# Early choice spread over several mix stages, routing buffers in spent columns of xT, gate operations and weight parts in another order around the slots

### What does this kernel compute?

```python
def _moe_ref(x, mu_k, mu_r, w_k, w_v, w_r):
    x_prev = np.concatenate([np.zeros((B, 1, D), dtype=np.float32), x[:, :-1, :]], axis=1)
    xk = mu_k * x + (1.0 - mu_k) * x_prev
    xr = mu_r * x + (1.0 - mu_r) * x_prev
    k = np.maximum(xk @ w_k, 0.0)
    v = k * k @ w_v
    r = 1.0 / (1.0 + np.exp(-(xr @ w_r)))
    return (r * v).astype(np.float32)

def _moe2_ref(x, w_gate, w_local, w1, w2):       # B, S, D, E, F = 4, 576, 512, 8, 1024
    logits = np.einsum('bsd,de->bse', x, w_gate)
    local_gate = 1.0 / (1.0 + np.exp(-np.einsum('bsd,de->bse', x, w_local).squeeze(-1)))
    for b in range(B):
        prev_e = -1
        for s in range(S):
            fresh_e = int(np.argmax(logits[b, s]))
            if s == 0 or local_gate[b, s] < 0.5:
                e = fresh_e
            else:
                e = prev_e if prev_e >= 0 else fresh_e
            prev_e = e
            ls = logits[b, s] - logits[b, s].max()
            p = np.exp(ls)
            p /= p.sum() + 1e-09
            h = np.maximum(x[b, s] @ w1[e], 0.0)
            out[b, s] = p[e] * (h @ w2[e])
```

### What does the change do?

- The steps of the early choice keep their work but stand at other places: TensorE turns the keeps after the first chunk of the v phase instead of in the r phase, and the steps behind it come some chunks later each; VectorE does the runs between inputs of the next group, and the inputs of its r phase after the first x2. Five dot products of the group of three tiles stay there instead of thirteen; the others go to the group of two.
- In the last group the rows of the first early tile are turned into another PSUM bank, before the first x2 instead of behind it, and VectorE and ScalarE follow; two weight parts of expert 0 come before the first x2 instead of four, and two parts of the second set of weights are loaded before the last two stores of x2.
- The routing buffers move out of the second half of we_hi into columns of xT that are spent. VectorE makes part 0 of the second set of weights ahead of the last logits, part 1 where part 0 was, and parts 2 and 3 before it reads the sums of the gates.
- In the final choice the operations on the gates come behind the one-hot matrices of the slots instead of between the steps toward them; find_slots stands three chunks earlier; the slots are read before the table is made.
- TensorE: sum_gates comes behind the wait for the table, with 18 idle turns ahead of it and 9 behind it, and 9 instead of 4 behind turn_rows (`IDLE_TURNS` is 36). GpSimd begins its two parts of the second set of weights only when VectorE has made four of its own.

```diff
-FILL = {4: (5, 6, 6, 0), 3: (6, 7, 0)}
+FILL = {4: (5, 6, 6, 0), 3: (0, 5, 0)}
...
-        routing = ExitStack()
-        sb("below_routing", [P, (EXP_CHUNKS + EXP_CHUNKS // 4) * D], to=routing)
...
+        def spent_piece(c):
+
+            piece = ExitStack()
+            if c:
+                sb(f"below_piece{c}", [P, (1 + TOK) * (c - 1) + 4 * D], to=piece)
+            return piece
...
+        piece = spent_piece(1)
+        by_slot = sb("by_slot", [P, NT, P], BF16, to=piece)
...
+        sb("below_by_slot_early", [P, (4 * EXP_CHUNKS - 3) * D // 2], to=piece)
+        by_slot_early = [sb("by_slot_early0", [P, GT, P], BF16, to=piece)]
...
 
-            store(first_tile(GROUPS - 1), 0)
-            for j in range(PARTS // 2):
-                sp.wait_ge(we_lo_ready, VPARTS + j + 1)
-                load_part(slice(j * P, (j + 1) * P), j)
-            store(first_tile(GROUPS - 1) + 1, 1)
-            for j in range(PARTS // 2, PARTS):
+            def load_next_part(j):
                 if j < VPARTS:
                     sp.wait_ge(we_lo_ready, VPARTS + j + 1)
                 else:
                     sp.wait_ge(we_last_lo_ready, LPARTS + j - VPARTS + 1)
                 load_part(slice(j * P, (j + 1) * P), j)
+
+            for j in range(2):
+                load_next_part(j)
+            for t in range(2):
+                store(first_tile(GROUPS - 1) + t, t)
+            for j in range(2, PARTS):
+                load_next_part(j)
             with sp.Fori(2, E + 1) as r:
                 for j in range(PARTS):
...
+            pool.wait_ge(we_lo_ready, 2 * VPARTS + PARTS // 2)
             pool.wait_ge(gates_summed, 1)
             last_parts(1, slice(1, 2))
...
 
                 if t == 1:
                     pe.wait_ge(x2T_ready, 1)
+                else:
+                    pe.wait_ge(xg_lo_ready, 2)
                 pe.wait_ge(x2_ready, first_tile(GROUPS - 1) + t + 3)
                 for c in range(DC):
                     mm = pe.transpose(ps_chain[:, P * c:P * (c + 1)], x2[:, t, P * c:P * (c + 1)], ident[:])
...
 
             ps_g = banks[:, 5, :]
 
-            def turn_rows(i, b):
+            def turn_rows(i, b, dst=ps_g):
 
                 pe.wait_ge(gathered[b], 16 * (i // 2) + 16)
                 pe.wait_ge(xg_lo_ready, i + 1)
                 for c in range(DC):
-                    mm = pe.transpose(ps_g[:, P * c:P * (c + 1)], xg[:, b, P * c:P * (c + 1)], ident[:])
+                    mm = pe.transpose(dst[:, P * c:P * (c + 1)], xg[:, b, P * c:P * (c + 1)], ident[:])
                 mm.then_inc(xg_turned, 1)
 
             def mix_group(g, tiles):
...
 
                     pe.wait_ge(k_copied, FC * g + f + 1)
                     keys_part(g, tiles, f)
-                    if last_group(g) and f == FC - 3:
+                    if last_group(g) and f == FC - 2:
                         find_early_slots()
 
                 pe.wait_ge(mix_lo_ready, 2 * DC * (g + 1) + 2)
...
                         mm = three_pass(ps_r[:, parity(n0, t), :], [a[1][:, c, P * t:P * (t + 1)] for a in (mix_hi, mix_lo)],
                                         [a[:, c, :] for a in wr], c == 0, c == DC - 1)
                     mm.then_inc(r_summed, 1)
-                    if group_before_last(g) and t == 1:
-                        turn_keeps(early)
 
 
                 for t in range(tiles):
...
                             pe.wait_ge(k2_lo_ready, FC * g + f + 1)
                         mm = three_pass(ps_v[:, parity(n0, t), :], [a[:, f, P * t:P * (t + 1)] for a in (k2_hi, k2_lo)],
                                         [a[:, f, :] for a in wv], f == 0, f == FC - 1)
-                        if group_before_last(g) and (t, f) == (0, 2):
+                        if group_before_last(g) and (t, f) == (0, 0):
+                            turn_keeps(early)
+                        if group_before_last(g) and (t, f) == (0, 6):
                             turn_last_runs(early)
-                        if group_before_last(g) and (t, f) == (1, 0):
+                        if group_before_last(g) and (t, f) == (1, 2):
                             turn_carries(early)
-                        if group_before_last(g) and (t, f) == (1, 3):
+                        if group_before_last(g) and (t, f) == (1, 5):
                             turn_chosen(early)
-                        if group_before_last(g) and (t, f) == (1, 6):
+                        if group_before_last(g) and (t, f) == (2, 2):
                             count_picks(early)
-                        if last_group(g) and (t, f) == (1, 1):
+                        if last_group(g) and (t, f) == (0, 6):
+                            turn_rows(0, 0, ps_chain)
+                        if last_group(g) and (t, f) == (1, 2):
                             turn_x2(0)
-                        if last_group(g) and (t, f) == (1, 2):
-                            turn_rows(0, 0)
-                        if last_group(g) and (t, f) == (1, 4):
+                        if last_group(g) and (t, f) == (1, 5):
                             logits(0)
                     mm.then_inc(v_summed, 1)
 
...
             pe.wait_ge(y_copied, 1)
             outputs(1, 0, first, range(0, 1))
             turn_hidden(1, 1)
-            outputs(1, 0, first, range(1, 6))
+            outputs(1, 0, first, range(1, 3))
             find_slots()
-            outputs(1, 0, first, range(6, FC)).then_inc(y_summed, 1)
-            sum_gates()
+            outputs(1, 0, first, range(3, FC)).then_inc(y_summed, 1)
+            keep_clock(IDLE_TURNS // 2)
             pe.wait_ge(tables_ready, 1)
             tiles = pe.value_load(table[0:1, 2 * MT:2 * MT + 1], min_val=EARLY + E, max_val=MT)
+            sum_gates()
+            keep_clock(IDLE_TURNS // 4)
             turn_rows(EARLY, 0)
-            keep_clock(IDLE_TURNS // 8)
+            keep_clock(IDLE_TURNS // 4)
             with pe.Fori(1, MT // 2) as k:
                 for b in range(2):
                     i = 2 * k + b
...
                 after(slotted)
+                dve.wait_ge(mix_hi_ready, 2 * DC * GROUPS)
                 dve.wait_ge(v_summed, first_tile(GROUPS - 1))
-                done(dve.tensor_tensor(by_slot_early[:, :, 0:D].rearrange("p a (b s) -> p a b s", s=P),
-                                       iota_slot[:].unsqueeze(1).unsqueeze(1).broadcast_to([P, FULL, GT, P]),
-                                       slot_early[:].rearrange("p (a b) -> p a b", a=FULL).unsqueeze(3)
-                                       .broadcast_to([P, FULL, GT, P]), ALU.is_equal))
+                for piece, c0 in zip(by_slot_early, (0, GT)):
+                    c1 = c0 + piece.shape[1]
+                    done(dve.tensor_tensor(piece[:], iota_slot[:].unsqueeze(1).broadcast_to([P, c1 - c0, P]),
+                                           by_token(slot_early[:, c0:c1], P), ALU.is_equal))
...
-                        to = min(at + (3 if tiles == GT else 2), left)
+                        to = min(at + (3 if tiles == GT else 1 if f < GT and last_group(g) else 2), left)
...
                     dve.wait_ge(mix_added, 2 * DC * (GROUPS - 1))
                     dve.wait_ge(logit_ready, NA)
                     fresh_choice(early)
-                if tiles_after:
-
+                if group_before_last(g):
+                    mix_inputs(g + 1, 0, tiles_after, range(0, 3))
+                    runs(early)
+                    mix_inputs(g + 1, 0, tiles_after, range(3, DC + 1))
+                else:
                     mix_inputs(g + 1, 0, tiles_after)
-                    if group_before_last(g):
-                        runs(early)
                     mix_inputs(g + 1, 1, tiles_after)
-                    if group_before_last(g):
-                        carries(early)
                 for t in range(tiles):
                     n = n0 + t
 
...
                     if group_before_last(g) and t == 0:
+                        carries(early)
+                        mix_inputs(g + 1, 1, tiles_after, range(0, 2))
                         choices(early)
-                        dots(n0, q0, q0 + 3)
+                        mix_inputs(g + 1, 1, tiles_after, range(2, DC + 1))
+                    elif group_before_last(g) and t == 1:
                         early_picks()
-                        dots(n0, q0 + 3, q1)
-                    elif group_before_last(g) and t == 1:
+                        dots(n0, q0, q0 + 2)
                         most_chosen()
-                        dots(n0, q0, q1)
+                        dots(n0, q0 + 2, q1)
                     elif group_before_last(g):
                         dve.wait_ge(mix_added, 2 * DC * GROUPS)
...
             n0 = first_tile(GROUPS - 1)
             rest_of_squares(GROUPS - 1, SIZES[-1])
             dve.wait_ge(r_summed, NT)
-            for j in range(PARTS // 2):
+            for j in range(2):
                 rest_of_part(0, slice(0, 1), j)
```

(141 more changed lines are left out.)

41 lines of the change are left out of this document (7 added, 34 removed).

### What does the profiler show before the change?

One profiled execution on the slowest core, in us unless ns is written; L12 is line 12 of the kernel. 1 busy time (PEld: TensorE's weight loads), 2 busy tenths in 40 slices (PEclk: granted clock), 3 DMA queues, 4 the chain that ended last, 5 costly groups with the idle time before them and its releaser, 6 DMA issues.

```text
span 639.5 us, 14837 instructions
## 1 busy us (share of the span) xinstructions
PE 611.0 (96%) x4488; PEld 508.4 (80%) x4489; DVE 414.9 (65%) x1164; ACT 319.9 (50%) x695; POOL 175.8 (27%) x243
## 2 busy tenths in 40 slices
PE   7999999999999999999899997699999999999994
PEld 6888888888788888889679875588788888888883
DVE  3777779555878788696889677866835335373621
ACT  4777779487236505714515643347625225362611
POOL 3554556500000000000000601752831621543240
PEclk9999999999999999999999998699999999999998
DMA  8978894011300010010006640785943612663000
GB/s 330 350 257 271 279 297 133 18 41 43 98 34 0 2 66 0 0 49 18 1 33 231 241 171 32 233 325 165 327 166 96 220 57 94 231 237 109 11 28 3
DMA packets 32934, 84.65 MB, mean 132 GB/s; under 512 B 4602, under 2 KB 7418, under 8 KB 32896
## 3 DMA queue, kind: packets, MB, share of 16 engines
q1 hardware_dynamic: 26816, 70.03, 31.8%
q0 software_dynamic: 3200, 8.92, 4.1%
q10 hardware_dynamic: 2880, 5.24, 2.5%
HBM read 76.04 MB, written 9.70 MB: 134 GB/s over the span
## 4 chain that ended last, share of the span: by engine, by line
PE 78%; DVE 11%; ACT 4%; issue 4%; POOL 1%; DMA 1%; DVEq 0%; ACTq 0%; POOLq 0%; SPq 0%
PE banks L859 20%; PE banks L861 19%; PE banks L860 19%; PE banks L735 3%; PE banks L1047 3%; PE banks L802 2%; DVE product L1449 2%; PE banks L811 2%; PE banks L765 2%; DVE mix_raw L1421 1%; PE banks L749 1%; ACT we_hi L1825 1%; PE banks L966 1%; PE banks L779 1%; PE banks L775 1%
## 5 line engine op out<-in xcount | busy, mean ns | idle before, releaser
L1449 DVE CUSTOM_DVE_ANT_0 product<-x,xT 128x512 f32<-128x512 f32 x120 | 77.6, 685 | 0.8 <-DMA xT<-in_w 0.4
L1738 ACT ACTIVATE prob<-neg,negmax 128x160 f32<-128x160 f32 (+1 forms) x136 | 59.1, 436 | 29.8 <-DVE negmax L1161 20.1
L1716 DVE TENSOR_SCALAR hid<-banks 128x512 f32<-128x512 f32 x36 | 24.9, 691 | 75.2 <-PE banks L861 74.0
L859 PE MATMUL banks<-we_hi,xg_hi 128*128 (+1 forms) x160 | 65.2, 408 | 6.1 <-DVE xg_lo L1404 5.8
L1845 ACT ACTIVATE k_sum<-banks 128x512 f32<-128x512 f32 (+2 forms) x40 | 21.4, 534 | 93.9 <-PE banks L861 89.0
L859 PE MATMUL banks<-we_hi,hid_hi 128*128 (+1 forms) x160 | 66.9, 418 | 0.8 <-DVE hid_lo L1551 0.8
L635 POOL TENSOR_TENSOR we_lo<-raw_end,we_hi 128x1024 f32 (+1 forms) x18 | 53.1, 2969 | 42.3 <-ACT we_hi L1825 40.4
L670 POOL MEMSET xg<- 128x1024 f32 x1 | 1.0, 957 | 227.2 <-ACT k_raw L1838 227.2
L861 PE MATMUL banks<-we_hi,xg_lo 128*128 (+1 forms) x160 | 63.1, 394 | 0.0
L860 PE MATMUL banks<-we_lo,xg_hi 128*128 (+1 forms) x160 | 62.9, 393 | 0.0
L861 PE MATMUL banks<-we_hi,hid_lo 128*128 (+1 forms) x160 | 62.6, 392 | 0.0
(11 more groups left out here) (294 smaller groups left out, 1461.5 us busy)
## 6 DMA issues: line engine op xcount, KB each, us to landing
xT<-in_w_e SPq DMA_DIRECT2D x36, 512.0 KB, 4.3
raw_end<-in_w_e SPq DMA_DIRECT2D x36, 512.0 KB, 5.0
qk<-in_qk_t SPq DMA_DIRECT2D x32, 448.0 KB, 5.8
vw<-in_v_t SPq DMA_DIRECT2D x32, 256.0 KB, 5.3
w_raw<-in_w_mix ACTq DMA_DIRECT2D x20, 256.0 KB, 4.1
x_rows<-x SPq DMA_DIRECT2D x17, 256.0 KB, 2.0
xT<-in_w SPq DMA_DIRECT2D x8, 256.0 KB, 3.4
vz<-in_v_z SPq DMA_DIRECT2D x8, 128.0 KB, 3.4
```

What stands on the lines that cost most here:

```text
L859: pe.matmul(dst, left[0], right[0], start=first, stop=False)
L1449: dve.tensor_tensor_reduce(product[:, k % 2, :], x2[:, t, :], w9(e), 1.0, 0.0, ALU.mult, ALU.add, dot[:, t % 2, e:e + 1]).then_inc(dotted, 1)
L1716: dve.tensor_scalar(hid[:, D * h:D * (h + 1)], ps_h[:, h, :], 0.0, None, ALU.max).then_inc(hid_ready, 1)
L1738: act.activation(prob[:, t % 2, c], neg[:, c], ACT.Exp, scale=-1.0, bias=negmax[:, t % 2, k:k + 1], accum_out=rsum[:, t % 2, k:k + 1]).the ...
```

### How fast was the old version?

| | before |
|---|---|
| median of 3 runs | 642.53 us (641.63 to 642.7) |
| the profiled execution's own time | 641.48 us |
| its span in the profile | 639.5 us |
| mean granted clock of TensorE | 0.986 of full speed |
| TensorE busy | 611.0 us (96%) |
| VectorE busy | 414.9 us (65%) |
| ScalarE busy | 319.9 us (50%) |
| GpSimd busy | 175.8 us (27%) |
| chain that ended last | PE 78%, DVE 11%, ACT 4%, issue 4% |

### What was expected?

TensorE was taken to set the end except where it waits for VectorE. Terms 2.5 + 6.7 + 1.5 = 10.7 us take 642.5 to 631.8 us, with 628.5 to 636.0 us in 8 of 10 cases.

### Did it help?

Run time went down by 1.4%.

The kernel after takes 632.81 us (median of 4 runs, 632.44 to 633.1), the kernel before 642.08 us beside it (641.03 to 642.7): 9.3 us less, ratio 0.9857, 95% interval 0.984 to 0.9874. The span of the profiled execution fell from 639.5 to 630.9 us.

What follows compares the result with a forecast made beforehand.

Steps and rivals of the forecast that it cites:

- The early choice: TensorE's waits for keeps, runs and carries (3.3 us) mostly go: 3 us expected, less 0.5 for a late first x2.
- The passage: Last output of the early tiles to the loop's first matmul: 13.2 to about 6.5 us, one-hots about 2 us earlier.
- The clock: Idle turns may hold TensorE's clock, at 0.50 until 410 us before, which cost some 1.5 us in the first matmuls.
- The way to the other side: VectorE, overfilled, delays last x2 and final choice by more than 10 us: about 645 us; slower by over 0.2% given 0.04.

### Why was the prediction right?

The kernel fell from 642.08 to 632.81 us, by 9.3 us, because TensorE waits less for VectorE at two places. In the early choice 3.3 us of waits went and 1.4 us of others came. Between the last output of the early expert tiles and the loop TensorE had waited 3.9 + 5.8 us; the way fell from 13.2 to 6.5 us, 0.4 + 0.7 of them still waits and some 4 us idle turns. 631.8 us was forecast.

*The early choice: about 3 us of waits go, 0.5 us are lost to a late x2, 2.5 us together.* It was 1.9 us. All three waits (1.8, 0.8 and 0.7 us) went. With the early choice alone put back the kernel took 636.44 us, 3.6 us more, and these waits came back. The loss was under-sized, and no row had given it: TensorE waited 1.0 us for the first x2 of the last group and 0.4 us at the start of the first early tile, 1.4 us in all, which leaves 1.9 us, as the counts of the final choice show (377.47 us instead of 379.35). The x2 is late because VectorE has both the moved dot products and two weight parts ahead of it: with the dot products and the early choice put back the wait was gone, and so it was with one weight part fewer and GpSimd's parts later.

*The passage: 13.2 us become 6.5.* It was 13.2 and is 6.5 us. Both halves have a run. With VectorE's two weight parts put back behind the sums of the gates (and GpSimd's new wait left out) they took 6.69 us again instead of 2.35, TensorE waited 5.4 us, and the kernel took 636.96 us (4.2 more). With the table made before the slots again, the gathers came 2.7 us later, TensorE waited 3.0 us for the one-hots of the gates instead of 0.4, and it took 635.94 us (3.1 more; the forecast took this half for some 2 us). In both runs the clock fell as well, so these times are not the price of the waits alone. The forecast also said the two parts would now be undisturbed; they are, but because they come early, not because GpSimd waits: without GpSimd's new wait the kernel took 632.74 us, the same. That the 6.5 us were met to the tenth is in part luck, for the forecast took the idle turns as free: with 4 of them instead of 36 the passage took 5.7 us, 0.8 us less. The kernel did not gain by that, since a wait for hid behind it grew by 0.9 us.

*The clock: 1.5 us, which the idle turns may give.* The clock did stay at 1.00 instead of 0.50, but that the turns do this was not borne out. With 4 turns instead of 36 it stayed at 1.00 too, through pauses of 2.4 and 1.4 us, and the time was 632.85 us. With all 36 and a pause of 3.0 us it fell to 0.50. What the runs point to is that the pauses of 3.9 and 5.8 us are gone. Whether the turns help in some executions stays open: two of the four with few turns show a lower mean clock (0.988 and 0.991 against 0.995 and 0.996) and took about 1 us longer than the other two.

*What the sum lacked.* 1.3 us: in the first tile of the loop TensorE waits for the hidden values (hid), because VectorE's last two weight parts take 5.46 us beside GpSimd's and stand ahead of them. It takes back about what the clock gives. With this, and with 1.9 instead of 2.5 us in the early choice, the forecast of 10.7 us becomes 8.8; the two profiled executions differ by 8.5 (641.48 and 632.94 us). The medians differ by 0.7 us more than that, within the spread of the runs of before (641.03 to 642.7 us). Against the two traces the forecast was 2.2 us too high, against the medians 1.4 us; part of its nearness is chance.

*The way to the other side*, that VectorE, with 22 dot products instead of 14 and a weight part ahead of the last logits, delays the final choice by over 10 us, did not happen: the counts of the final choice came 1.9 us earlier, and all that came in between is the 1.4 us above.

The pieces undone one at a time cost 3.6, 3.1 and 4.2 us, 10.9 together, more than the 9.3 of the whole. They do not add up, since a pause brought back also took the clock down in two of the three runs and a later wait away (the 1.3 us for hid); whether other pieces of the change cost something was not tried. Left open, since not tried alone: find_slots three chunks earlier, the gate operations behind the one-hots, and the new order of the first set of weights. The buffers' move was not tried apart either; by the text of the change it is what frees the half of we_hi for the parts made early.

That the waits left over are not free gains was shown by removing them. With GpSimd's two parts behind all six of VectorE's, the wait for hid went and the kernel took 637.23 us, as the gather of a later tile was issued 3.2 us later and TensorE waited 3.0 us for it. With GpSimd's parts of the first set behind four of VectorE's, and x2 one part earlier, it took 632.58 us: the wait for x2 gone, 0.8 us for the keeps of the final choice in its place. Only with these two, one of GpSimd's parts made early and 4 idle turns together was it lower, 631.83 us, and by a difference that is not sure. The reading that fits all these runs is that the time in which VectorE and GpSimd can make weight parts is short as a whole; it was not tried by leaving weight parts out.

### What carries over to other kernels?

When a wait for an engine is removed, look at what that engine was pushed in front of: of the 4 us of waits that are left here, those of 1.3, 1.0 and 0.4 us could each be removed, and each time waits of nearly their length or longer stood elsewhere. Work of GpSimd has to be placed in the plan of VectorE as if it were VectorE's own, and GpSimd's queue in turn holds the gathers behind it. A long pause of TensorE can cost more than its length, since the clock can fall with it: with the table made before the slots one wait was longer by 2.6 us and one of 1.3 us was gone, and the kernel took 3.1 us more. But idle turns are only worth their place when a run without them is slower, and here it was not (632.85 against 632.81 us).

### What did the runs show of the hardware?

A weight part of VectorE (128x1024, both inputs in SBUF) takes 1.2 us alone and 2.1 to 3.4 us beside GpSimd's, and it is no even slowing: an operation of 0.30 us that began 0.17 us behind a GpSimd operation of 2.40 us took 2.39 us and ended 0.16 us after that one. Nor does VectorE always lose: where it had begun first, its two parts kept their 2.35 us and GpSimd's part took 3.22 us instead of 2.4. The Trainium skill, page "SBUF — State Buffer", section "SBUF: two separate sides", calls the port pair of the two engines "an exclusive lock, not a bandwidth split", held for the whole instruction by the one that starts first, where the operation of VectorE has two inputs in SBUF and that of GpSimd reads SBUF. The rows of upto_gt (0.30 us alone, 2.39 us) agree with that.

TensorE's clock showed two levels, 1.00 (2.4 GHz) and 0.50 (1.2 GHz), with shares between them only in stretches that hold a change. In the profiled executions it fell around pauses of 2.8, 3.0 (in two kernels), 3.1, 3.9 and 5.4 us, also where 18 idle turns stood right ahead of the pause (the 3.1 us and one of the 3.0), and stayed up in the kernel with pauses of 2.4, 1.4 and 2.2 us and few idle turns. At 0.50 a matmul of the loop started every 0.43 instead of 0.23 us.
